# Routing lists cut one tile later in a fused local-mixing and mixture-of-experts kernel

### Which function is being tuned?

```python
w = exp(weight_gen - max); w = w / (sum(w) + 1e-9)
x = einsum('bshk,bskhg->bshg', w, windows_of_7(x_pad))      # [N=14336, 192]
noisy = x @ w_gate + log1p(exp(x @ w_noise)) * noise         # [N, 8]
top2 and their softmax weights from noisy
for e in experts:                                            # w1 192x1024, w2 1024x192
    h = maximum(x[mask] @ w1[e], 0)
    out[mask] += weight * (h @ w2[e])
```

### What does the change do?

The list after n chunks goes up to tile `sure(n)` = 8(n-1)+1 instead of 8(n-1), which equals `filled(n)`. The first list has nine tiles, the later ones eight, each beginning one tile further on (tile 9, 17, ... instead of 8, 16, ...), and the last 22 instead of 23 (from tile 97). SyncE's two waits and the writing of the pads move along. The routing, the scatters and the order of TensorE's work in time slots stay where they were.

```diff
-assert all(TPC * (n - ALONE + 2) <= filled(n) for n in range(ALONE - 1, CHUNKS))
-LAST = TILES - TPC * (SHARED + 1)
+def sure(n):
+    return TPC * (n - ALONE + 2) + 1
+
+assert all(sure(n) <= filled(n) for n in range(ALONE - 1, CHUNKS))
+LAST = TILES - sure(CHUNKS - 1)
...
                 group, k = t // TPC, t % TPC
                 if t == LAST_FROM:
                     write_pads()
-                if k == 0 and group <= SHARED + 1:
-                    sp.wait_ge(table_ready, (group + 1) * 3)
-                    sp.wait_ge(rows_sent, group + 2 if group <= SHARED else CHUNKS)
+                for n in range(ALONE - 1, CHUNKS + 1):
+                    if t == (sure(n - 1) if n >= ALONE else 0):
+                        sp.wait_ge(table_ready, (n - ALONE + 2) * 3)
+                        sp.wait_ge(rows_sent, min(n, CHUNKS))
                 load_rows(t)
...
-                    yield first + AT_COUNTS + 1, lay_out(n, (n - ALONE + 1) * TPC, TPC)
+                    yield first + AT_COUNTS + 1, lay_out(n, sure(n - 1), TPC)
...
-                yield SHARED * SLOTS + AT_COUNTS + 1, lay_out(CHUNKS, (SHARED + 1) * TPC, LAST, final=True)
+                yield SHARED * SLOTS + AT_COUNTS + 1, lay_out(CHUNKS, LAST_FROM, LAST, final=True)
...
-            emit(lay_out(2, 0, TPC))
+            emit(lay_out(ALONE - 1, 0, sure(ALONE - 1)))
```

### What did one profiled run look like?

One profiled execution on the slowest core, in us unless ns is written; L12 is line 12 of the kernel. 1 busy time (PEld: TensorE's weight loads), 2 busy tenths in 40 slices (PEclk: granted clock), 3 DMA queues, 4 the chain that ended last, 5 costly groups with the idle time before them and its releaser, 6 DMA issues.

```text
span 1249.0 us, 35682 instructions
## 1 busy us (share of the span) xinstructions
PE 1150.6 (92%) x12139; PEld 1045.0 (84%) x12139; DVE 865.2 (69%) x1738; ACT 662.2 (53%) x1120; POOL 681.6 (55%) x494
## 2 busy tenths in 40 slices
PE   5666799999999999999999999999898999999996
PEld 2332598998989899898998989899898999999996
DVE  6889597895969879596895969869596543333332
ACT  6874545646455564545546455564644544444442
POOL 1046266484756748466584765748566573333333
PEclk9787799999999999999999999999999999999998
DMA  9996435344343443425344353343533354333322
GB/s 314 259 331 186 130 51 133 55 100 94 71 108 64 110 81 100 98 48 129 62 100 92 56 126 58 105 84 78 111 54 80 57 131 79 48 49 51 47 21 26
DMA packets 110638, 124.22 MB, mean 99 GB/s; under 512 B 11383, under 2 KB 102799, under 8 KB 108814
## 3 DMA queue, kind: packets, MB, share of 16 engines
q0 software_dynamic: 45024, 46.59, 23.4%
q1 hardware_dynamic: 65454, 75.34, 20.6%
HBM read 62.24 MB, written 59.63 MB: 98 GB/s over the span
## 4 chain that ended last, share of the span: by engine, by line
PE 42%; POOL 24%; DVE 12%; issue 10%; DMA 7%; ACT 4%; SPq 1%; DVEq 0%; POOLq 0%; ACTq 0%; PEldq 0%
POOL sorted_rows L383 15%; POOL out_rows L394 8%; PE psum L1101 6%; PE psum L1104 6%; PE psum L1103 6%; PE psum L1084 4%; PE psum L1088 4%; PE psum L1085 4%; PE psum L1086 4%; PE psum L1087 4%; DVE prod L650 2%; DVE hidden L879 2%; DMA st<-sorted_rows 2%; DMA sorted_rows<-rows,pos 2%; PE psum L1073 2%
## 5 line engine op out<-in xcount | busy, mean ns | idle before, releaser
L394 POOL DMA_INDIRECT out_rows<-late,st x238 | 390.2, 1640 | 408.7 <-ACT late L518 279.6
L879 DVE SCALAR_TENSOR_TENSOR hidden<-psum,hidden 128x512 f16<-128x512 f32 x476 | 327.9, 689 | 317.6 <-ACT hidden L507 313.2
L507 ACT ACTIVATE hidden<-psum 128x512 f16<-128x512 f32 x476 | 283.8, 596 | 441.0 <-PE psum L1088 440.9
L1101 PE MATMUL psum<-w2s,hidden 128*128 x1904 | 469.2, 246 | 4.7 <-ACT late L518 4.7
L1103 PE MATMUL psum<-w2s,hidden 128*128 x1904 | 469.2, 246 | 0.0
L1104 PE MATMUL psum<-w2s,hidden 128*128 x1904 | 469.2, 246 | 0.0
L1084 PE MATMUL psum<-xT,w1s 128*128 128x256 f16 x952 | 259.9, 273 | 1.0 <-ACT xT L503 1.0
L1085 PE MATMUL psum<-xT,w1s 128*128 128x256 f16 x952 | 259.9, 273 | 0.0
L1086 PE MATMUL psum<-xT,w1s 128*128 128x256 f16 x952 | 259.9, 273 | 0.0
L1087 PE MATMUL psum<-xT,w1s 128*128 128x256 f16 x952 | 259.8, 273 | 0.0
L1088 PE MATMUL psum<-xT,w1s 128*128 128x256 f16 x952 | 259.8, 273 | 0.0
(11 more groups left out here) (175 smaller groups left out, 1197.2 us busy)
## 6 DMA issues: line engine op xcount, KB each, us to landing
st<-sorted_rows SPq DMA_DIRECT2D x119, 202.0 KB, 3.2
xb<-in_x SPq DMA_DIRECT2D x12, 1344.0 KB
out_rows<-zeros SPq DMA_DIRECT2D x19, 576.0 KB
st<-in_moe_w SPq DMA_DIRECT2D x5, 768.0 KB, 9.7
out_rows<-late,st POOLq DMA_INDIRECT x238
wb<-in_weight_gen SPq DMA_DIRECT2D x14, 224.0 KB
w2s<-in_moe_w SPq DMA_DIRECT2D x3, 768.0 KB, 12.8
sorted_rows<-pads SPq DMA_DIRECT2D x9, 202.0 KB
```

Of the source, the lines that this page charges most:

```text
L394: pool.indirect_dma_start(out=out, out_offset=bass.IndirectOffsetOnAxis(ap=xr[t % XB][:, s, D + E:D + E + 1].bitcast(I32), axis=0), in_=yo ...
L507: act.activation(hh[:, 2 * q:2 * q + 2, :].rearrange("p j t -> p (j t)"), psH[q][:, :], ACT.Relu).then_inc(hh_ready, 1)
L879: v.scalar_tensor_tensor(hl[:, hq, :].rearrange("p j t -> p (j t)"), psH[q][:, :], 0.0, hh[:, hq, :].rearrange("p j t -> p (j t)"), ALU.ma ...
L1101: nc.tensor.matmul(o, hh[:, j, hs], hi, start=(j == 0 and s == 0), stop=False, skip_group_check=True)
```

### How long did it take before?

| | before |
|---|---|
| median of 3 runs | 1253.07 us (1252.03 to 1254.75) |
| profiled execution, time | 1250.83 us |
| its span | 1249.0 us |
| TensorE matmul busy | 1150.6 us (92%) |
| VectorE busy | 865.2 us (69%) |
| GpSimd busy | 681.6 us (55%) |
| ScalarE busy | 662.2 us (53%) |
| mean granted TensorE clock | 0.974 |

### What happened to the run time?

Change in run time: -2.5%.

| | before | after |
|---|---|---|
| median, first comparison | 1252.55 us | 1220.46 us |
| lowest and highest | 1247.1 to 1254.75 (4 runs) | 1219.57 to 1222.21 (4 runs) |
| ratio, 95% interval | | 0.9752 [0.9718, 0.9785] |
| profiled execution, time and span | 1250.83, 1249.0 us | 1221.09, 1219.3 us |
| TensorE matmul busy | 1150.6 us | 1145.7 us |

What follows compares the result with a forecast made beforehand. TensorE was taken to bound the kernel where the change acts, missing only ten waits for loaded rows. Sum: 1253.1 - 25.6 = 1227.5 us, with nothing from the clock; range 1224 to 1233 us.

Steps and rivals of the forecast that it cites:

- the term of 25.6 us: TensorE's transposes wait for a tile's rows ten times between 281 and 1000 us; all 25.6 us should go.
- about 6 us before it is needed: Load of a tile after the moved wait: 9.0 - 2.6 = 6 us early, so all ten waits go.
- The strongest case against: GpSimd falls behind with scatters and adds; output-copy waits grow to 3 us per group, time 1254 to 1256 us; no separate chance.
- nothing back from the clock: TensorE stays at full 2.4 GHz in the stretch without stalls, so no gain from the clock was expected.
- the place of the last pause: Last of the ten waits: load of tile 96 held until a scatter lands at 960.50 us; TensorE idle 3.23 us.
- one more tile in eight: The lists cost VectorE a few small operations for one more tile in eight; VectorE is not the limit.

### Why the prediction had the cause and missed the size

**The main cause.** The changed kernel took 1219.61 us where the kernel before took 1252.22, 32.6 us less. TensorE bounds this kernel in its steady part, and ten times, once per routed chunk, it stood still for 2.1 to 3.2 us, because the next tile's rows were loaded only after the scatters of the chunk had landed: 25.6 us in the trace before, none after the change. The other 7 us are the clock's: behind some of these pauses TensorE worked at half speed for 3.4 us, and without pauses it no longer does. One tile more in the list moves the wait for the scatters to a tile that TensorE needs about 9 us later. With the new lists kept and only the waits set back by one tile, the pauses came back (24.8 us in ten) and the time was that of before, 1251.35 against 1252.69 us, ratio 0.9994 [0.9977, 1.0010]; so the new lists by themselves bring next to nothing.

**Right: the term of 25.6 us and that all of it goes.** The forecast took the ten pauses as removed in full, since the load would come about 6 us before it is needed. Afterwards the load was issued at 501.16 us for transposes at 510.57 us; with 3.8 us to land that leaves 5.6 us. With 21.6 us of added products at the places of the pauses the changed kernel took 1241.35 us, 21.7 us more (the two times are from two chips), so it had no slack left there.

**Right: GpSimd does not fall behind.** The strongest case against was that adds and scatters delay the output copies. TensorE's wait for them was 3.1 us before and 3.2 us after, in nine places.

**Wrong: "nothing back from the clock".** This term was set to zero and measured 5.5 to 7.5 us; it is the step that failed, and nearly the whole of what the sum lacked (the rest is the kernel before, summed from 1253.1 us and timed at 1252.2 to 1252.7). I had judged the clock from the stretch without pauses, where it is at 1.00 throughout, and inferred that pauses of 2.1 to 3.2 us leave it there. But the trace before shows a 10 us window at 0.83 right behind two of the ten pauses: products 0.16 us apart instead of 0.08 for 3.4 us, at 1.2 instead of 2.4 GHz. From one pause to the next TensorE needs 72.23 us, and 73.85 and 73.65 us where such a drop lies between, so one drop costs 1.4 to 1.6 us. Other executions had more: with the waits set back, one had four behind its ten pauses. The mean clock of 23 executions of the kernel before had a median of 0.970, against 0.9755 after the change. Over 1250 us these 0.0055 are 6.9 us of full speed, and the measured gain is 32.6 - 25.6 = 7.0 us above the pauses; at about 1.5 us each that would be four or five drops in the median execution, an estimate.

What shows that it is the clock: with the kernel before left as it is and 11 meaningless products in each of the ten pauses, TensorE's timetable stayed the same (23.8 us of products and 1.8 us of waits for 25.6 us of waits), and the kernel was 5.7 us faster, ratio 0.9958 [0.9938, 0.9979], at a mean clock of 0.975. With 10 products it was 6.3 and 6.8 us faster on two chips; counted with the waits that were left, 5.5 and 7.5 us of that are the clock's.

The Trainium skill, "TensorE: Matmul & The Clock Gate", section "HAM oscillation — how this bites in real kernels", tells of a kernel whose waits for loads send the clock back to its lower level again and again. By that section the pauses could cost more than their length, and the runs agree: 1.4 to 1.6 us more behind some of them. The same page of the Trainium skill, section "What's actually happening", gives two levels of the clock, 1.2 and 2.4 GHz, and the spacings of 0.16 and 0.08 us agree.

**Wrong, without effect on the sum: the place of the last pause.** The forecast put the wait at 960 us before tile 96. Counting the first loads of the lists shows tile 88; tile 96 did not wait, and tile 8 neither. The sum stood, as it took the waits from the rows and not from the count of groups. An experiment did suffer: 11 products put before tile 96 as well, where nothing was to be filled, cost 3.7 us by the medians, more than half of what filling the pauses had won. The forecast also charged VectorE with one more tile in eight; only the first list has nine tiles, the later ones have eight as before.

**The range.** It ran from 1224 to 1233 us and was built from the length of the pauses and a single median of three runs, with no room for a gain from the clock. More executions of the kernel before would have warned: it scatters over 13.0 us in 23 executions, 1244.72 to 1257.74, and over its 69 executions on three chips each 0.001 of mean clock less goes with 1.0 us more (correlation -0.74). Carried to 0.9755, the clock of the changed kernel, that line gives 1246.3 us, 6 us below the median with all pauses still in place. The width alone is a weaker sign: with the pauses filled 12 executions lie within 5.2 us and the changed kernel's six within 3.9 us, but 12 executions with the waits set back, pauses and drops included, also lay within 5.9 us.

**Open:** why a drop follows one pause and not the next. In the profiled execution before, 2.41 and 2.42 us had one behind them, 3.12 and 3.23 us had none; with the waits set back 2.29 us had one and 3.60 us had none. Nor is it settled whether the filling before tile 96 cost more than its length. The start of the kernel differs by 1 to 3 us between single executions, which no run here explains.

### What carries over to other kernels?

A short stop of the busiest engine costs its length and then, sometimes, slow work behind it: look at the granted clock in windows of some 10 us behind each pause, not only at the mean of a long stretch. Where a list of work is cut at a safe bound, take the bound exactly, since here one more item in the earlier list let the load wait behind useful work and not in front of it. To price a suspected clock effect, fill the pause with work of the same length that nobody reads, and leave the timetable as it is.

### What was not expected of the hardware?

- A pause of 2.41 us halved TensorE's clock for 3.4 us (transposes 0.80 instead of 0.51 us for six). In three profiled executions with such pauses a drop followed two of ten, four of ten and three of eleven. The shortest pause with a drop was 2.29 us, the longest without one 3.60 us.
- The seven of these drops that lie between two pauses cost 1.4 to 1.65 us of TensorE's time each, while the stretches between the pauses otherwise repeated to 0.01 us.
- Executions of the kernel with these pauses spread by a standard deviation of 3.0 us (69 executions), and with the same pauses filled by products that nobody reads by 1.2 to 1.9 us. With the waits set back it was 1.6 us in one run and 3.7 us in another, so the pauses do not always widen it.
